# Order of ScalarE's ramp and high half in the first tile of a linear-attention and two-layer MLP kernel

**Trace summary.** One profiled execution on the slowest core, in us unless ns is written; L12 is line 12 of the kernel. 1 busy time (PEld: TensorE's weight loads), 2 busy tenths in 40 slices (PEclk: granted clock), 3 DMA queues, 4 the chain that ended last, 5 costly groups with the idle time before them and its releaser, 6 DMA issues.

```text
span 881.1 us, 16061 instructions
## 1 busy us (share of the span) xinstructions
PE 871.0 (99%) x6528; PEld 712.0 (81%) x6528; DVE 607.6 (69%) x993; ACT 415.8 (47%) x739; POOL 0.8 (0%) x10
## 2 busy tenths in 40 slices
PE   8999999999999999999999999999999999999997
PEld 7777888888888888878888888888888888888886
DVE  8899987677777777745677865556556565565653
ACT  5655544344435334433455644544544544544543
POOL 0000000000000000000000000000000000000000
PEclk9999999999999999999999999999999999999999
DMA  6754332225123221301443301101001001000001
GB/s 189 217 172 149 119 113 77 76 61 172 41 78 119 72 79 49 109 2 36 161 163 107 144 1 72 37 1 72 36 1 73 36 0 73 36 1 0 36 1 39
DMA packets 31343, 66.53 MB, mean 76 GB/s; under 512 B 3232, under 2 KB 18080, under 8 KB 29728
## 3 DMA queue, kind: packets, MB, share of 16 engines
q1 hardware_dynamic: 30992, 65.39, 22.6%
q10 hardware_dynamic: 272, 0.05, 0.0%
HBM read 47.35 MB, written 18.09 MB: 74 GB/s over the span
## 4 chain that ended last, share of the span: by engine, by line
PE 96%; DVE 2%; issue 1%; DMA 0%; ACT 0%; SPq 0%; ACTq 0%; DVEq 0%
PE ps L555 45%; PE ps L514 44%; PE ps L352 2%; PE ps L441 2%; PE ps L393 1%; PE ps L426 1%; PE ps L248 1%; DMA raw_sb<-raw 0%; DVE dec_sb L314 0%; DVE dec_sb L301 0%; PE ps L404 0%; DVE w_hl L503 0%; DVE h_sb L570 0%; DVE kx_sb L310 0%; DVE am_sb L366 0%
## 5 line engine op out<-in xcount | busy, mean ns | idle before, releaser
L555 PE MATMUL ps<-g_hl,w_hl 128*128 128x512 f32 x1728 | 428.6, 392 | 0.0
L514 PE MATMUL ps<-x_hl,w_hl 128*128 128x512 f32 x1728 | 423.5, 390 | 2.5 <-ACT a_sb L566 2.2
L514 PEld LDWEIGHTS ps<-x_hl,w_hl 128*128 128x128 f32 x1728 | 323.8, 188 | 72.0 <-DVE w_hl L503 2.5
L555 PEld LDWEIGHTS ps<-g_hl,w_hl 128*128 128x128 f32 x1728 | 321.1, 188 | 70.6 <-DVE g_hl L586 0.4
L582 ACT ACTIVATE g_hl<-g_sb 128x512 fp32r<-128x512 f32 x192 | 120.6, 628 | 152.0 <-DVE g_sb L575 147.5
L586 DVE TENSOR_TENSOR g_hl<-g_sb,g_hl 128x512 fp32r<-128x512 f32 x192 | 131.9, 687 | 58.4 <-ACT g_hl L582 58.3
L599 DVE TENSOR_SCALAR a_sb<-h_sb 128x512 f32<-128x512 f32 x96 | 41.0, 427 | 140.0 <-ACT h_sb L593 140.0
L593 ACT ACTIVATE h_sb<-ps,bias 128x512 f32<-128x512 f32 x96 | 66.1, 688 | 120.5 <-PE ps L514 120.5
L607 ACT ACTIVATE h_sb<-a_sb 128x512 f32<-128x512 f32 x96 | 60.7, 633 | 66.3 <-DVE a_sb L602 66.3
L566 ACT ACTIVATE a_sb<-ps,bias 128x512 f32<-128x512 f32 x96 | 65.8, 685 | 42.6 <-PE ps L514 42.0
L570 DVE SCALAR_TENSOR_TENSOR h_sb<-a_sb 128x512 f32<-128x512 f32 x96 | 65.9, 687 | 21.4 <-ACT a_sb L566 21.4
(11 more groups left out here) (68 smaller groups left out, 303.2 us busy)
## 6 DMA issues: line engine op xcount, KB each, us to landing
w_raw<-w SPq DMA_DIRECT2D x32, 384.0 KB, 3.4
raw_sb<-raw SPq DMA_DIRECT2D x22, 448.0 KB, 4.6
x_dram<-o_hl SPq DMA_DIRECT2D x6, 1536.0 KB, 5.9
x_hl<-x_dram SPq DMA_DIRECT2D x6, 1536.0 KB, 6.4
raw_sb<-raw SPq DMA_DIRECT2D x22, 228.4 KB, 3.2
v_sb<-v_in SPq DMA_DIRECT2D x24, 192.0 KB, 2.8
out<-o_hl SPq DMA_DIRECT2D x17, 256.0 KB, 2.1
x_dram<-y_sb SPq DMA_DIRECT2D x40, 96.0 KB, 2.1
```

Of the source, the lines that this page charges most:

```text
L514: mm = pe.matmul(ps[:, bank, :], w_hl[:, j, a, k * P:(k + 1) * P], x_hl[:, slot, c, k, :], start=k == 0 and i == 0, stop=k == KT - 1 and i ...
L555: mm = pe.matmul(ps[:, O_BANK + k, :], w_hl[:, j, a, DM + k * P:DM + (k + 1) * P], g_hl[:, m % 3, c, :], start=j == 0 and i == 0, stop=j = ...
```

**Starting point.**

| | us |
|---|---|
| time, median of 3 runs | 882.89 (882.6 to 883.04) |
| profiled execution, its time | 882.88 |
| profiled execution, its span | 881.1 |
| TensorE matmuls busy | 871.0 (99%) |
| VectorE busy | 607.6 (69%) |
| ScalarE busy | 415.8 (47%) |

**Computes.**

```python
# attention with a decayed state, B=4, H=8, S=768, D=48
for t in range(S):
    state = alpha[:, :, t, :, None] * state + einsum('bhd,bhe->bhde', k[:, :, t], v[:, :, t])
    y[:, :, t] = einsum('bhd,bhde->bhe', q[:, :, t], state)
x = y.transpose(0, 2, 1, 3).reshape(3072, 384)

# layer 1: w_in (384, 2048), w_out (2048, 384)
h = x @ w_in
g = where(h >= 1, h, where(h <= -1, 0, (h + 1) ** 2 / 4))
x = g @ w_out

# layer 2: other weights of the same shapes
h = x @ w_in
out = (h * cos(h)) @ w_out
```

**Change tried.** In layer 1, ScalarE's instructions of the first tile are put in another order. The ramps of steps 0 and 1 stay where they were. The ramp of step 2 follows directly that of step 1, ahead of the high half of weight block 4, a guard of the attention and the high half of g of step 1. The ramps of steps 3 to 15 each move ahead of the high half of g of the step before (and of the attention's copies that follow that). From step 16 on nothing is changed. No instruction is added or taken away.

```diff
         def act_mlp(act, s, urgent=None, later=None):
             for m in range(STEPS):
-                act_ramp(act, s, m)
+                if not 2 <= m < FT:
+                    act_ramp(act, s, m)
+                if m == 1:
+                    act_ramp(act, s, 2)
                 if evacuated(m) is not None:
                     act_evac1(act, s, evacuated(m))
                 if m + EARLY_W < FT:
@@ -680,6 +683,8 @@
                     act_w_hi(act, s, FT + m - (STEPS - FT + 3))
                 if later is not None and m < FT:
                     later(act, m)
+                if 2 <= m < FT - 1:
+                    act_ramp(act, s, m + 1)
                 if m < FT:
                     act_g_hi(act, s, m)
                 if urgent is not None:
```

**Outcome.** New time over old: 0.9986, so close to no change.

The changed kernel takes 881.89 us (median of 22 runs, 881.07 to 882.34) against 883.11 us of the kernel before (22 runs, 882.55 to 883.54). The ratio is 0.9986, with a 95% interval of 0.998 to 0.9991: a gain of 1.2 us or 0.14%, the interval 0.8 to 1.8 us. The profiled execution took 881.68 us, its span 879.8 us.

What follows compares the result with a forecast made beforehand. VectorE was taken to pace the start of the stretch and TensorE the rest; 2.1 us won by step 5's product, less 0.1 lost later, gave 882.9 - 2.0 = 880.9 us, range 880.3 to 882.2.

Steps and rivals of the forecast that it cites:

- the gaps before step 5: TensorE idle before the h products of steps 3, 4 and 5: 0.52, 0.16 and 1.52 us, each ending at a late ramp.
- Main cause of the gain: Ramps queued behind a high half of g waiting for VectorE; moving them ahead starts step 5's product 2.1 us earlier.
- the 1.52 us gap before step 5: Largest of three TensorE gaps, before step 5's h product, ending at a ScalarE ramp run at 54.28 us, input ready about 51.5.
- The first gap: 0.52 us before step 3's h product; mostly not won, as a low half of g holds the next product at about 46.65.
- The sum: From about 46.65 us, products of 2.29, 2.04 and 2.04 us put step 5's at about 53.0 instead of 55.12: 2.1 us.
- The step that failed: After step 5's product, nearly all of the 2.1 us was taken to last to the end, less 0.1.
- The reason given: After step 5, low halves of g lay about 4 us ahead of their use, so TensorE's smaller lead over VectorE would do.
- The rival: High half of g waits via a ramp for the next h product; 0.6 us in four steps, about 884.8; slower: chance 0.05.
- VectorE's busy time between 80 and 100 us: Sign for the strongest risk: VectorE, busy 19.63 of 20 us there, can't catch up after a delayed high half of g.
- The milder case: VectorE gives half of the gain back, near 882 us; called more likely than the strongest risk, without its own chance.

**Why the prediction was right on direction and range, and missed where the gain goes.**

The changed kernel takes 881.89 us against 883.11 us, a gain of 1.2 us. The prediction was 880.9 us (a gain of 2.0 us), range 880.3 to 882.2. The direction and the gaps before step 5 came out as forecast. The gain was not kept as forecast: TensorE gave 1.24 us back behind step 16. The measured gain of 0.14% lies within 0.2%, to which the prediction gave a chance of 0.4, less than the 0.55 for more than 0.2%. In what follows, the product of step m is its h product, and the lead is the time by which it starts earlier than in the kernel before.

- **Main cause of the gain, as forecast.** ScalarE's ramps of steps 2 to 4 stood in its queue behind a high half of g that waited for VectorE, while TensorE needed them to free the bank of its next h product: 2.20 us of TensorE's time were idle between 40 and 60 us, and 0.43 us after the change. Moved ahead, they let step 5's product start at 52.91 instead of 55.12 us. With only the ramps of steps 5 to 15 moved, the 1.52 us gap before step 5 stayed and the kernel took 884.14 us. The Trainium skill (PSUM — Partial Sum Buffer, Engine vs sequencer instructions) says that ScalarE's and VectorE's queues are strictly first in, first out. The traces agree: in the kernel before, the high half of g ran at 52.73 us after a wait of 2.17 us, and the ramp behind it only at 54.28, though its product was there from about 51.5.

- **The first gap hardly counts, as forecast.** The product with w_out behind step 3's was to start at about 46.65 us, held by a low half of g; it started at 46.62, after 0.42 us of waiting for that half. Of the 0.68 us won at step 3's product only 0.15 were kept. Step 5's product was put at 53.0 and came at 52.91.

- **A term left out.** The sum had no more gain behind step 5. There was 0.1 us more by step 6, and at step 11 the kernel before lost another 0.24 us to its ramp of step 10 (the product with w_out ahead of it started at 83.24, and such products follow each other after 2.04 us, so step 11's could have started at 85.28; it started at 85.52). With the change the lead at step 16 was 2.63 us. The 0.42 us that were left out hid a part of the loss: without them the gain would have been about 0.8 us.

- **The step that failed: that nearly all of the 2.1 us would last to the end, less 0.1.** At step 17's product TensorE waited 0.95 us for the ramp of step 16; the lead fell from 2.63 to 1.52 us there and to 1.39 at step 18. The reason given, that low halves of g lay 4 us ahead of their use, looked at the wrong deadline. The edge of the moved stretch had to be looked at: the ramp of step 16 is the first that is not moved, and it stands behind the high half of step 15 and two copies just as the old ones did.

- **The rival was right in kind, wrong in size and place.** The prediction named as its strongest risk that a high half now waits for a ramp which waits for the next h product, and that VectorE can't catch up. It guessed four steps with 0.6 us each; that is 2.4 us and would give 883.3, not the 884.8 that stands there, which takes 3.9 us. The kind of wait was right: the high half of g of step 14 ran at 106.15 us behind the ramp of step 15, VectorE stood still 2.07 us for it, and so the high half of step 15 and the ramp of step 16 were late. It happened once. Between 40 and 120 us thirteen ramps waited for their product, 19.7 us in all, and VectorE waited for a high half only this one time. VectorE's busy time between 80 and 100 us, 19.63 of 20 us, was no sign of a loss: it was 19.66 with the change, and TensorE had no gap there. The wait came between 100 and 120 us, where VectorE is busy only 16.68 us. The milder case, which the prediction called more likely, a time near 882 us with half of the gain given back, hit the number. Its reason, that VectorE gives it back, holds only in part: with the ramp of step 16 moved as well, VectorE waited as long and most of the loss was gone. So the hit is partly luck, and the point forecast of 880.9 was not drawn from this case.

- **Main cause of the loss, shown from two sides.** The ramp of step 16 kept its old place, and VectorE's work ahead of it was late because the high half of step 14 was tied to the product of step 15. With the ramp of step 16 moved too, the gap was gone and the kernel took 880.55 us (0.9971 of the kernel before, 0.996 to 0.9983), though VectorE still waited 2.08 us; of that wait 0.26 us reached TensorE two steps on, where it needed an output bank that VectorE empties. With the ramp of step 15 put back behind the high half of step 14 and the split of x, VectorE waited 0.70 us, the ramp of step 16 started at 112.38 us instead of 113.44, the gap was gone again, and the kernel took 880.36 us (0.9967, 0.9955 to 0.9979). The gap needs both. It does not need TensorE's lead: with the ramps of steps 2 to 4 left in their old places the lead at step 15 was only 0.3 us, and the same gap of 0.95 us was there, 10.86 us behind the start of step 15's product in both kernels. The gap adds 1.11 us: the 0.95 us, and 0.16 us because gapless products start 2.04 us apart though each is 2.20 us long. From step 16's product to step 17's it is 5.19 us (108.99 to 114.18) where it was 4.08 before (111.62 to 115.70).

- **Sum.** 2.21 us at step 5, 0.1 and 0.32 by step 16, less 1.11 at step 17 and 0.13 by step 18, is 1.39 us; the spans differ by 1.3 us, the medians by 1.2. The 0.13 us is the start of the product behind the gap: the product with w_out at 117.40 comes 3.22 us behind step 17's, where it was 3.09 before.

- **What the later moves are worth.** With only the ramps of steps 2 to 4 moved, the kernel took 882.27 us (0.9989, 0.998 to 0.9998): the lead of 2.2 us at step 5 was cut to 1.2 by a 1.00 us gap before step 6, where the ramp of step 5 stood behind the high half of step 4, though VectorE waited for no high half there. So moving the ramps of steps 5 to 15 saves that gap and the small one at step 11 and pays for it with the gap at step 17. What it is worth on balance is not shown: the medians differ by 0.4 us, and their intervals overlap.

What stays open: single executions of the changed kernel lie between 881.07 and 882.34 us, and only one of them was traced, as of every other kernel here; whether the gap at step 17 is as long in the others isn't known.

**What to carry to other kernels.**

When an instruction is moved ahead in an engine's queue for a stretch of steps, look at both edges of the stretch: the first instruction that is not moved is where the old wait comes back, and it can cost more than before, because TensorE is now earlier (1.00 us before step 6, with three ramps moved) or because what stands ahead of it is now later (0.95 us before step 17). A move also ties what it overtakes to the moved instruction's own input; here a high half whose operand was ready at 104.73 us ran at 106.15 because it stood behind a ramp that waited for a product. Follow such a tie to its next use on TensorE, rather than comparing busy shares: VectorE busy 98% of a stretch cost TensorE nothing there, and one wait of VectorE of 2.07 us, with an unmoved ramp behind it, cost 1.1 us.

**What was not expected of the hardware.**

The order of instructions was all that differed, and the chain that it made had the same length to the hundredth of a microsecond in two kernels whose TensorE was 2.2 us apart (2.25, 10.12 and 10.86 us behind step 15's product). The start of layer 1 is less steady: two of the profiled executions were 0.3 and 1.2 us behind from its first products on, so a lead has to be counted from there, and not from absolute times.
